# v's projections among the first attention tiles, value products in whole precision, and two q and k groups inside the first linear pass

## The edit

The value products take v and the turned probabilities as fp32 wholes: no high and low parts of either. Two experts of a pair write the two halves of 64 rows of one PSUM bank, so that nothing is joined; VectorE multiplies the sums by the share straight from PSUM, where GpSimd did so before. Turned probabilities are copied once, even pieces by ScalarE, odd ones by VectorE, and kept in four buffers and two more. Values follow their tiles by four and not by two. The projections of v come behind those of q and k, among the first four tiles, and the gate's steps behind them. In the first batch, two groups (q and k of the first experts, first 384 columns) are placed in the opening's last chunk. Of the weights, v's are prepared ahead of wo's, and the MLP's are fetched a little later in GpSimd's order.

```diff
@@ -71,15 +71,29 @@
 
     UPD = NC - 1
 
-    GROUPS = ([(0, ep, tg) for ep in range(EP) for tg in range(NG)] + [(2, c, 0) for c in range(NC)]
-              + [(1, ep, tg) for ep in range(EP) for tg in range(NG)])
-    PROJ = len(GROUPS)
-    V_FROM, K_FROM = EP * NG, EP * NG + NC
+
+    QK_GROUPS = [(w, ep, tg) for ep in range(EP) for w in (0, 1) for tg in range(NG)]
+
+    EARLY = 2
+    FIRST_GROUPS = [(0, 0, 0), (1, 0, 0), (0, 1, 0), (0, 0, 1), (1, 0, 1), (1, 1, 0), (0, 1, 1), (1, 1, 1)]
+
+    V_FROM = len(QK_GROUPS)
+    PROJ = V_FROM + NC
+
+    def group_at(n, first):
+
+        qk_groups = FIRST_GROUPS if first else QK_GROUPS
+        return qk_groups[n] if n < V_FROM else (2, n - V_FROM, 0)
+
+    def groups_to(w, ep, first):
+
+        return max(n for n in range(V_FROM) if group_at(n, first)[0:2] == (w, ep)) + 1
+
     TILES = E * NC
     UNITS = E * NU
 
     PAIRS = EP * NU
-    OR = 3
+    OR = 4
 
     def tile_at(n):
 
...
+
+    PT_FROM = [0] + [PT_LAST[4 * q + 3] for q in range(PAIRS)]
+    PTH = PTN // 2
+    assert all(x % 2 == 0 for x in PT_FROM)
...
+
+    def proj_bank(n, first):
+
+        if first and n < EARLY:
+            return n
+        return B_PROJ[n % 4] if n < V_FROM else (B_AV, B_ON)[n % 2]
 
 
 
@@ -135,11 +159,11 @@
 
 
     MIXTURE = []
-    for n in range(PROJ):
+    for n in range(V_FROM):
         MIXTURE.append(("project", n))
-        if n == PROJ - 2:
-            MIXTURE += [("scores", 0), ("scores", 1), ("exp", 0)]
-    MIXTURE += [("exp", 1)]
+        if n == V_FROM - 2:
+            MIXTURE.append(("scores", 0))
+    MIXTURE += [("scores", 1), ("exp", 0), ("project", V_FROM), ("exp", 1), ("project", V_FROM + 1)]
...
-        if n % 2 == 0 and n >= 4:
-            MIXTURE.append(("half", n // 2 - 2))
-        last = [("values", n - 2)] if n >= 2 else []
+        if n % 4 == 0 and n >= 8:
+            MIXTURE.append(("mult", n // 4 - 2))
+        last = [("values", n - 4)] if n >= 4 else [("project", V_FROM + 2 + n)]
         if n >= 4 * E - 2:
             MIXTURE += last
             last = []
         if n + 2 < TILES:
             MIXTURE.append(("exp", n + 2))
         MIXTURE += norm[1] + last
-        if n % 2 == 0 and n >= 4:
-            MIXTURE.append(("join", n // 2 - 2))
         if n % 4 == 3:
             if n >= 7:
-                MIXTURE.append(("share", n // 2 - 2))
+                MIXTURE.append(("share", n // 4 - 1))
             MIXTURE.append(("weights", n // 4))
 
-    at = MIXTURE.index(("project", K_FROM - 1)) + 1
-    for i in range(GATE_STEPS + 1):
-        MIXTURE.insert(at + 2 * i, ("gate", i))
-    assert ("weights", 0) in MIXTURE[at + 2 * GATE_STEPS + 1:]
+
+    gate_from, gate_to = MIXTURE.index(("project", PROJ - 1)) + 1, MIXTURE.index(("scores", 8))
+    for i in reversed(range(GATE_STEPS + 1)):
+        MIXTURE.insert(gate_from + (gate_to - gate_from) * i // (GATE_STEPS + 1), ("gate", i))
+    assert MIXTURE.index(("gate", GATE_STEPS)) < MIXTURE.index(("share", 0))
 
     TAIL = NORM
+
+    OPENING = list(LINEAR_ALONE)
+    for n, behind in ((0, ("scale", NC - 1)), (1, ("lscores", NC - 1))):
+        OPENING.insert(OPENING.index(behind) + 1, ("project", n))
+    assert MIXTURE[:EARLY] == [("project", n) for n in range(EARLY)]
+
+    def mixture_of(b):
+
+        return MIXTURE[EARLY:] if b == 0 else MIXTURE
...
-        order = [("up", 0), ("half", UNITS - 2), ("join", UNITS - 2), ("values", TILES - 2), ("up", 1), ("values", TILES - 1),
-                 ("half", UNITS - 1), ("join", UNITS - 1), ("up", 2), ("share", UNITS - 1)]
+        order = [("up", 0), ("mult", PAIRS - 2)] + [("values", m) for m in range(TILES - 4, TILES)]
+        order += [("up", 1), ("share", PAIRS - 1), ("up", 2), ("mult", PAIRS - 1)]
...
+        with nc.sbuf_tensor("probs_t", [P, 4, NC, MT], fp32) as probs_t:
+            pass
+        x_all = sb("x_all", [P, 4 * NC * MT], fp32r)
...
-        probs_t = x_all[:, :].rearrange("p (u a j c) -> p u a j c", u=2, a=2, j=NC)
...
-        with nc.sbuf_tensor("x1_wide", [P, NC, E * 2 * HD], fp32) as x1_wide:
-            x1 = x1_wide[:, :, 0:DM]
-
-        vh = sb("vh", [P, NC, EP, 4, HD], fp32r)
-        v_high, v_low = vh[:, :, :, 0:4:3, :], vh[:, :, :, 1:3, :]
-
+
+        x1 = sb("x1", [P, NC, DM])
+        v_s = x1[:, :, 0:E * HD]
         with nc.sbuf_tensor("fs", [P, 7 * 512], fp32) as fs:
+            pass
+
+        with nc.sbuf_tensor("probs_b", [P, NC, MT], fp32) as probs_b:
             pass
         prod = fs[:, 0:512].rearrange("p (n t) -> p n t", n=NP)
         inv = fs[:, 512:1024].rearrange("p (n t) -> p n t", n=NP)
         kn = fs[:, 1024:1536].rearrange("p (n t) -> p n t", n=NP)
         qs_fs = fs[:, 1536:2048].rearrange("p (n t) -> p n t", n=NP)
-        qs_x1 = x1_wide[:, 0, :].rearrange("p (n t) -> p n t", n=NP)
...
-        def outputs(u):
-
-            return bank((B_AV, B_ON)[u % 2], MT)
+        def probs(u):
+
+            return probs_t[:, 3, :, :] if u == 0 else probs_b if u == 1 else probs_t[:, (u - 2) % 4, :, :]
+
+        def outputs(q):
+
+            return psum[:, (B_AV, B_ON)[q % 2], 0:MT], psum[:, (B_AV, B_ON)[q % 2], MT:2 * MT]
...
             load_raw(pool, raw_k, wk, "raw_k")
+            pool.wait_ge(s["raw_q"], IN_RAW)
+            g.tensor_scalar(raw_q, raw_q, SCALE, None, ALU.mult).then_inc(s["raw_scaled"], 1)
+            load_raw(pool, raw_v, wv, "raw_v")
+            load_raw(pool, raw_v, w_gate, "raw_gate")
             pool.dma_start(raw_o, wo.rearrange("e h d -> (e h) d").rearrange("(t p) d -> p t d", p=P))\
                 .then_inc(s["raw_o"], 16)
-            load_raw(pool, raw_v, wv, "raw_v")
-            load_raw(pool, raw_v, w_gate, "raw_gate")
-            pool.wait_ge(s["raw_q"], IN_RAW)
-            g.tensor_scalar(raw_q, raw_q, SCALE, None, ALU.mult).then_inc(s["raw_scaled"], 1)
 
             def raw_low(n, out, raw_in):
 
                 pool.wait_ge(s["raw_hi"], n)
                 g.tensor_tensor(out[:, LO, :, :], raw_in, out[:, HI, :, :].bitcast(fp32), ALU.subtract)\
                     .then_inc(s["raw_split"], 1)
-
-
-            pool.wait_ge(s["kT_done"], NC // 2)
-            for i in range(len(PIECES)):
-                fetch(i)
 
             def split(i):
                 name, n = PIECES[i]
@@ -514,13 +547,16 @@
             pool.wait_ge(s["g_in"], 16)
             raw_low(RAW_Q, wqk_s[:, 0, :, :, :], raw_q)
             raw_low(RAW_K, wqk_s[:, 1, :, :, :], raw_k)
+
...
                                     ALU.mult).then_inc(s["scl_done"], 1)
-                elif step == "share":
-                    q = n // 2
-                    pool.wait_ge(s["sum_done"], b * UNITS + n + 1)
-                    pool.wait_ge(s["share_out"], b * PAIRS + q + 1)
-                    if q >= OR:
-                        pool.wait_ge(s["wo_done"], b * NC + 2 * ((q - OR) // EP) + 2)
-                    g.tensor_tensor(ont[:, q % OR, HI, :], osum[:, q % 2, :], share[:, :], ALU.mult)\
-                        .then_inc(s["ont_hi"], 1)
-                    g.tensor_tensor(osum[:, q % 2, :], osum[:, q % 2, :], share[:, :], ALU.mult)\
-                        .then_inc(s["ont_mul"], 1)
+                elif step == "mult":
+                    q = n
+                    pool.wait_ge(s["ont_mul"], b * PAIRS + q + 1)
                     pool.wait_ge(s["ont_hi"], b * PAIRS + q + 1)
...
-                elif step == "turn":
+                elif step == "turn" and n % 2 == 0:
                     x = n
                     n, j0, nj = PTC[x]
                     u = n // 2
                     act.wait_ge(s["pt_done"], b * PTN + x + 1)
-                    if n % 2 == 0 and j0 == 0 and u >= 2:
-                        act.wait_ge(s["av_done"], b * UNITS + u - 1)
-                    copy(probs_t[:, u % 2, HI, j0:j0 + nj, (n % 2) * P:(n % 2 + 1) * P],
-                         quad(B_PT[x % 2])[:, 0:nj, :]).then_inc(s["pt_hi"], 1)
-                elif step == "half":
-
-                    u, q, even = n, n // 2, n % 2 == 0
-                    act.wait_ge(s["av_done"], b * UNITS + u + 1)
-                    if q >= 2:
-                        act.wait_ge(s["ont_lo"], b * PAIRS + q - 1)
-                    to, fr = (slice(0, HD), slice(HD, P)) if even else (slice(HD, P), slice(0, HD))
-                    copy(osum[to, q % 2, :], outputs(u)[fr, :]).then_inc(s["half_done"], 1)
+                    if u >= 4 and x == PT_FROM[u // 2]:
+                        act.wait_ge(s["av_done"], b * PAIRS + u // 2 - 1)
+                    copy(probs(u)[:, j0:j0 + nj, (n % 2) * P:(n % 2 + 1) * P],
+                         quad(B_PT[0])[:, 0:nj, :]).then_inc(s["pt_act"], 1)
                 elif step == "share":
-                    q = n // 2
+                    q = n
                     act.wait_ge(s["share_done"], b * PAIRS + q + 1)
                     if q > 0:
                         act.wait_ge(s["ont_mul"], b * PAIRS + q)
```

(139 more changed lines are left out.)

27 lines of the change are left out of this document (10 added, 17 removed).

## What the kernel has to compute

```python
for t in range(S):                                   # linear attention, 8 heads
    state = alpha[:, :, t, :, None] * state + einsum('bhd,bhe->bhde', k[:, :, t], v[:, :, t])
    y[:, :, t] = einsum('bhd,bhde->bhe', q[:, :, t], state)
x = y.transpose(0, 2, 1, 3).reshape(B, S, H * D)     # 4 x 768 x 384
logits = x @ w_gate; topk = two largest; w = softmax over them
for e in range(4):                                   # causal attention of each expert
    q, k, v = x @ wq[e], x @ wk[e], x @ wv[e]        # 768 x 64 each
    a = softmax(causal(q @ k.T / 8))
    out += gate weight of e * (a @ v @ wo[e])
xn = (out - mean) / sqrt(var + 1e-6) * g_ln
result = out + relu(xn @ w_ch1) @ w_ch2              # 384 -> 1536 -> 384
```

## Baseline

| what | before |
|---|---|
| time, median of 3 | 781.68 us (779.97 to 783.45) |
| the profiled execution: its time, its span | 778.73 us, 777.1 us |
| TensorE busy (PE), granted clock | 718.4 us, 92%; 0.987 of 2.4 GHz |
| VectorE, ScalarE, GpSimd busy | 473.5, 297.5, 167.7 us |
| chain that ended last | PE 70%, DVE 11%, issue 5%, ACT 5%, POOL 3% |
| low parts of the turned probabilities and x (L713, DVE) | x152, 75.4 us, 510 ns each |
| their high parts (L592, ACT) | x152, 65.8 us, 455 ns each |
| PE busy in tenths, 40 slices | 6669897999999898999999989899999998989998 |

### Profiler output for the unedited kernel

One profiled execution on the slowest core, in us unless ns is written; L12 is line 12 of the kernel. 1 busy time (PEld: TensorE's weight loads), 2 busy tenths in 40 slices (PEclk: granted clock), 3 DMA queues, 4 the chain that ended last, 5 costly groups with the idle time before them and its releaser, 6 DMA issues.

```text
span 777.1 us, 16194 instructions
## 1 busy us (share of the span) xinstructions
PE 718.4 (92%) x6320; PEld 666.5 (86%) x6320; DVE 473.5 (61%) x1181; ACT 297.5 (38%) x773; POOL 167.7 (22%) x240
## 2 busy tenths in 40 slices
PE   6669897999999898999999989899999998989998
PEld 5559787998999887899989978899989997879998
DVE  6866875367564687447575487635665568854322
ACT  1124785221112488421211368622211148842211
POOL 6965594100000014300000002411000000431000
PEclk9999999999999999999999999899999999989999
DMA  9995000032543200003635400000533030000000
GB/s 142 169 298 125 2 1 1 1 62 43 89 56 66 79 1 2 2 1 62 83 63 78 107 0 2 1 1 22 82 49 56 9 95 0 3 1 1 22 21 21
DMA packets 120138, 37.23 MB, mean 48 GB/s; under 512 B 114896, under 2 KB 115680, under 8 KB 120064
## 3 DMA queue, kind: packets, MB, share of 16 engines
q1 hardware_dynamic: 116320, 26.36, 21.8%
q0 software_dynamic: 3744, 9.85, 4.2%
HBM read 25.17 MB, written 4.72 MB: 38 GB/s over the span
## 4 chain that ended last, share of the span: by engine, by line
PE 70%; DVE 11%; issue 5%; ACT 5%; POOL 3%; POOLq 0%; ACTq 0%; DVEq 0%
PE psum L1110 20%; PE psum L1124 19%; PE psum L1012 6%; PE psum L1015 3%; PE psum L1049 3%; PE psum L1085 3%; PE psum L951 3%; DVE x_all L713 2%; PE psum L967 2%; PE psum L1065 2%; PE psum L931 2%; ACT x_all L592 2%; DVE qk L713 1%; DVE xn L865 1%; PE psum L1094 1%
## 5 line engine op out<-in xcount | busy, mean ns | idle before, releaser
L1110 PE MATMUL psum<-qk,w 128*128 128x256 f32 x1296 | 184.5, 286 | 0.0
L1124 PE MATMUL psum<-w,qk 128*128 128x384 f32 x864 | 179.2, 344 | 2.8 <-ACT share L592 2.3
L1110 PEld LDWEIGHTS psum<-qk,w 128*128 128x128 f32 x1296 | 168.2, 188 | 3.1 <-issue 1.2
L1124 PEld LDWEIGHTS psum<-w,qk 128*128 128x128 f32 x864 | 145.1, 188 | 7.3 <-DVE qk L878 3.1
L878 DVE SCALAR_TENSOR_TENSOR qk<-psum,qk 128x256 fp32r<-128x256 f32 x144 | 60.7, 422 | 146.4 <-ACT qk L677 146.0
L677 ACT ACTIVATE qk<-psum 128x256 fp32r<-128x256 f32 x144 | 55.2, 383 | 228.5 <-PE psum L1110 228.5
L713 DVE TENSOR_TENSOR x_all<-psum,x_all 128x512 fp32r<-128x512 f32 (+3 forms) x152 | 75.4, 510 | 29.2 <-ACT x_all L592 27.6
L592 ACT ACTIVATE x_all<-psum 128x512 fp32r<-128x512 f32 (+3 forms) x152 | 65.8, 455 | 42.7 <-PE psum L979 25.8
L713 DVE TENSOR_TENSOR qk<-psum,qk 64x384 fp32r<-64x384 f32 (+1 forms) x88 | 48.9, 556 | 38.3 <-ACT qk L592 37.3
L1065 PE MATMUL psum<-x_all,vh 128*128 128x256 f32 (+1 forms) x384 | 67.8, 300 | 3.9 <-ACT share L592 3.8
L637 ACT ACTIVATE px<-psum,nm 128x640 f32<-128x640 f32 (+2 forms) x96 | 61.0, 635 | 20.2 <-DVE nm L832 18.9
(11 more groups left out here) (123 smaller groups left out, 985.4 us busy)
## 6 DMA issues: line engine op xcount, KB each, us to landing
q_swap<-qk SPq DMA_DIRECT2D x32, 192.0 KB, 3.5
ld<-in_alpha_dram SPq DMA_DIRECT2D x24, 192.0 KB, 3.2
ld<-in_q_dram SPq DMA_DIRECT2D x24, 192.0 KB, 4.0
ld<-in_k_dram SPq DMA_DIRECT2D x24, 192.0 KB, 4.6
w_in<-in_moe_w_ch_dram POOLq DMA_DIRECT2D x6, 768.0 KB, 10.4
out_dram<-x_wide POOLq DMA_DIRECT2D x18, 192.0 KB, 2.3
ldv<-in_v_dram SPq DMA_DIRECT2D x24, 96.0 KB, 4.2
ldv<-in_v_dram SPq DMA_DIRECT2D x24, 64.0 KB, 3.6
```

The costliest lines, as they stand in the source:

```text
L1110: ins = mm(bank(B_UP[m % 2], MT), w1[:, wa, kt, f * P:(f + 1) * P], xnt[:, xa, kt, c0:c0 + MT], start=kt == 0 and wa == xa == HI, stop=kt ...
L1124: ins = mm(bank(B_ACC[t], DM), hid(m)[:, ha, t * P:(t + 1) * P], w2[:, wa, f, :], start=f == 0 and ha == wa == HI, stop=f == FT - 1 and wa ...
```

## Forecast, written ahead of the run

It took TensorE, busy 92% of the span behind the opening, as the bound: 781.7 - 31.5 (value products) - 6 (v's projections) - 3 (groups in the opening) + 2 (VectorE's chain) = 743 us, range 725 to 763.

## Timing with the edit

Run time went down by 2.3%.

The changed kernel takes 763.96 us (median of 4 runs, 763.45 to 764.34) against 781.5 us before (779.97 to 783.45): a ratio of 0.9774, 95% interval 0.9751 to 0.9797. That is 17.5 us less, where the prediction had 38.5 us less. The profiled execution took 764.34 us with a span of 762.7 us. The two profiled executions are 14.4 us apart, since that of the kernel before, at 778.73 us, was shorter than its median.

A forecast was written before the change was run, and what follows sets the result against it.

The forecast's parts named there:

- The value products shrink on TensorE by 31.5 us: Attention: value products fall from 73.1 us (384 at 190 ns) to 41.6 us as whole-precision pairs, 31.5 us less on TensorE.
- The halves run side by side, 486 ns a step: New value products: pairs on two array halves overlap, 72 steps at 486 ns and 24 at 276 ns, 41.6 us.
- TensorE bounds the attention, and neither VectorE nor ScalarE is the limit: Attention: TensorE busy about 17 of 20 us is the bound; VectorE and ScalarE, 16 to 17, do not take over.
- the copies that fall away: VectorE and ScalarE each lose half their copies of turned probabilities, 128 of about 500 ns each before; no term in the sum.
- v's projections fill TensorE's waits, 6 us less: First attention tiles: v's projections move where TensorE idles 3 us in 20; 1.5 us a batch, 6 us less in all.
- Two groups inside the opening, 3 us less: Opening: two of eight q and k groups, 1.7 us each, go beside the last chunk; 3 us less.
- 2 us more for VectorE's longer chain at each pair's end: End of each pair in the attention: the longer chain through VectorE adds 2 us in all.

## Review

### Why the prediction had the direction and missed the size

**The main cause.** The kernel became faster because passes over the turned probabilities, and joins, went off VectorE and ScalarE, on which TensorE had waited in the attention; TensorE got through its own work no sooner. In the second batch, from the first projection to the first down product (the first of the MLP's second weights), TensorE's waits fell from 8.5 to 3.3 us and the stretch from 74.0 to 69.2 us, and outside the waits it is 65.5 and 65.9 us. The change without its two losing or idle parts (v's projections among the tiles, two q and k groups inside the opening) gave 755.5 us against 777.96 us beside it, ratio 0.9704. The kernel before, with nothing changed but VectorE's pass over the low parts of the turned probabilities left out (every matmul still issued), fell to 765.43 us, ratio 0.9821: this pass alone is 12.5 to 14 us of about 23. In the changed kernel a second pass put back cost 7.0 us (770.97 against 763.96 us).

The remaining 9 to 10 us were not taken apart. By the traces, TensorE's waits for the joins (1.6 to 2.3 us a batch), for the share (1.6) and for the copies of q and k (1.7) went too. The last is not the work of the whole products: v's projections now stand last, between these copies and the first scores, and that order was not tried alone. The first projection came 3.4 us earlier in the span, where the change also prepares the weights in another order; that was not tried alone either, and openings of the unchanged code differ by 2.5 us among runs. And some 3 us are the clock's: the profiled kernel before ran 6.8 us of its third and of its fourth batch at 1.2 GHz, the changed one no part of them.

**"The value products shrink on TensorE by 31.5 us": the step that failed.** The old products were priced at 73.1 us, their group's busy time divided by its count, 190 ns each. From start to start six of them took 0.73 us, 0.12 us each, and at that price 288 of them, with 96 of half the width, were about 41 us. A step of a pair costs 0.49 us before and 0.51 us after. With every product issued twice, the products' own time in the second batch rose by 10.6 us before and 9.1 us after; the prices of the prediction ask for 18 and 10. So the price of the new products held and that of the old ones did not. What there was to save on the products themselves was 1.7 us a batch, and TensorE's time outside its waits did not become shorter. The Trainium skill, "Perfetto Trace Analysis", section "Identifying the Most-Contended Engine", says that a high share of matmul busy time does not tell how near TensorE is to its limit, since matmuls are pipelined. The trace agrees: groups with 73.1 and 69.1 us of busy time cost nearly the same per step.

**"The halves run side by side, 486 ns a step": right, and a little low.** Records of the two halves start within 0.01 us of each other, and a further step of two such products costs 279.99 - 279.56 = 0.43 us. A step that stands alone costs 0.58 us: some 0.15 us come on top each time that the products take turns with those on the whole array; what they are made of was not tested. The Trainium skill, "TensorE: Matmul & The Clock Gate", section "The mechanism" of its part on packing, says that tiles of the array on different positions start about 4 ns apart and overlap; here they start 0 to 10 ns apart.

**"TensorE bounds the attention, and neither VectorE nor ScalarE is the limit": half wrong.** It was read from 17 busy microseconds in 20, that is from the same busy times. With the products doubled, about 10 us more of TensorE's work in a batch lengthened the old kernel's second batch by 5.8 us, so part of it fell into waits; the same in the changed kernel lengthened it by 8.3 of 9.1. The forecast counted the copies that fall away and gave them no price, and they paid for most of the change.

**"v's projections fill TensorE's waits, 6 us less": wrong in sign.** With v's projections put back ahead of the tiles, still behind those of q and k, and the rest of the change kept, the kernel took 757.47 us, 6.5 us less than with them among the tiles. Once the second pass was gone there were few waits to fill: the attention of later batches got 0.8 us longer by the move on average. In the first batch the projections of v had stood between those of q and the first scores, over the transfer of the swapped q. Without them TensorE waited 4.8 us for it, as the waits of the changed kernel from 40 to 140 us show:

```profile
PE psum L1059 <- DMA q_swap<-qk: 4.8, 1, 4.8
PE psum L1110 <- POOL ont L580: 4.4, 1, 4.4
PE psum L1039 <- DVE fs L761: 2.7, 1, 2.7
```

The second row is a wait for GpSimd, which split a piece of the MLP's weights first; before it was 1.2 us. It is still 4.1 us with v's projections ahead, so another part of the change causes it; which one was not tested. The third is the early group's own.

**"Two groups inside the opening, 3 us less": nothing came of it.** With and without them, v's projections ahead in both, the ratios to the kernel before are 0.9676 (0.9633 to 0.9718) and 0.9704 (0.9659 to 0.9749). TensorE takes its steps in order: the group waited 2.7 us for VectorE (L761) in the changed kernel, 4.7 us with v's projections ahead, and the chunk's own products stood behind it.

**"2 us more for VectorE's longer chain at each pair's end": of the right kind.** The first down product of a batch waits 1.7 us for VectorE's multiplication (L871) where it waited 0.6 us before, 4.4 us more over four batches; against it stand the 1.6 to 2.3 us a batch for the joins that are no longer there, to which the forecast gave no price.

**The sum.** 31.5 us that TensorE did not save, 6 us with the wrong sign, 3 us of nothing, against some 23 us that had no term, of which 12.5 to 14 are the pass that VectorE no longer makes: 743 us forecast, 763.96 measured, just outside 725 to 763. That it came so near, and on the right side, is luck: the term that carried the forecast was not there, and the one that carried the result was missing.

### What to carry to other kernels

Price a matmul by the step from its start to the next start inside a run, never by its group's busy time over its count (190 ns where the step is 0.12 us), above all where short groups of different kinds alternate. Where three engines are each busy for about 80% of a stretch, give a price to the work taken off each of them, and treat a bound on one as open until something shows it. Before moving work out of a gap into another, look at what it stood over: here it hid a transfer.

### What the runs showed of the hardware

- One whole fp32 product leaves two records. On half the array with 256 columns they start 0.21 us apart inside a run, each with a partner on the other half; a product of high or low parts leaves one record, and the next starts about 0.12 us later. The Trainium skill, "FP8 and Floating Point Precision", section "TensorE Precision Notes", counts four passes through the array for a true fp32 product; two records of 0.21 us fit with four passes of about 0.105.
- The granted clock in the changed kernel's first batch was low where TensorE had just waited or ran thin. By windows of 10 us (window, TensorE, its weight loads, VectorE, ScalarE and GpSimd busy, granted clock, DMA share, GB/s):

```profile
60.00:70.00 10.00, 5.21 (x28) 4.83 (x27) 4.75 (x9) 3.64 (x8) 9.79 (x6) 0.82 0.92 192
70.00:80.00 10.00, 9.67 (x58) 9.13 (x57) 4.05 (x8) 4.92 (x12) 4.59 (x2) 0.83 0.10 27
...
100.00:110.00 10.00, 6.99 (x50) 4.60 (x48) 4.42 (x9) 4.50 (x14) 9.84 (x6) 1.00 0.00 0
110.00:120.00 10.00, 8.61 (x41) 6.90 (x43) 2.57 (x10) 2.96 (x10) 1.96 (x4) 0.66 0.00 0
```

The clock went to its lower level (1.2 GHz) during the 4.8 us wait for the swapped q and during the 4.4 us wait for GpSimd, and once more just behind the 2.7 us wait for VectorE ahead of the first early group: nine projection products took 3.12 us there (at 45.9 us) where nine took 1.78 us at 2.4 GHz. A wait cost more than its own length. How much of the first batch's loss is the clock's was not measured apart. In the kernel before it was low for 6.8 us each in the third and fourth batch (0.51 granted from 495 to 502 us, TensorE busy 6.41 of 7.00 us), whose attention took 1.5 us longer than the second's.
